# Half tiles of a pooled attention packed for maxima and weights, queries placed by one instruction, weight splits moved into the last two heads

## The diff under test

- **Maxima.** The half tile's three matmuls of 384 columns become two of 288: `k_pair` holds the high keys 0 to 575 on partitions 0 to 63 and 576 to 1151 on 64 to 127, and `qT_max` holds the 64 queries in columns 512 to 575 above and 576 to 639 below, with zeros elsewhere. Rows 64 to 127 of the result are the same queries with the other half of the keys; `finish_max` first copies these maxima across (a new DVE instruction and a wait on it). All maxima are taken from high parts alone. 14 matmuls and reductions a head in place of 15 (`MAXIMA`).
- **Weights.** `p_high` has 640 columns a key tile; SP copies the half tile's 64 low columns beside its 64 high ones (`low_moved`, 64 elements of fp16 to a piece, 1152 pieces a head). One load then serves both, two matmuls a key tile in place of three: 126 in place of 135 a head. The upper 64 rows are partial results; they are carried unscaled in `x_all` and `tail_sum`, moved by two DMAs after the last head, and added and scaled on DVE for the two last token tiles' worth of rows (`scale_tails`, `total_tails`).
- **Queries.** `qT_both` keeps low over high as they come from the turn, placed by one ACT instruction of 128 partitions. `kT_both` (high over low) times it gives the two cross products; `qT_one`, a DMA copy of the high rows over the maxima row, times `kT_one` gives high times high. SP issues three copies a pair of heads in place of one, and three a head for the keys in place of one.
- **Orders.** All `step` functions are rewritten; the k and q parts run one head earlier, the first two tiles of the next head's scores are in the step of this one.
- **Projections.** The first piece of `split_w` comes one place earlier; w_out is loaded once head 30 is scored; `high_of_w_out` and `low_of_w_out` run in the last steps of the attention, as do `exp_h` of tile 0 and all of tile 1's `project_in`.

```diff
@@ SP, load(n) @@
+                    for h in range(2):
+                        sp.dma_start(k_pair[h * HALF:(h + 1) * HALF, r, :].bitcast(fp32),
+                                     kT_both[r][0:D, h * KH:(h + 1) * KH].bitcast(fp32)).then_inc(k_paired[r], 16)
...
+                n = n - 2
+                if n.within(0, HEADS):
+                    sp.wait_ge(dve_low, n.count(lambda m: len(DVE_LO) * (m + 1)))
+                    sp.wait_ge(pool_low, n.count(lambda m: len(POOL_LO) * (m + 1)))
+                    sp.dma_start(p_high[:, r, :].rearrange("p (t c) -> p t c", c=QPAD)[:, :, SQ:QPAD],
+                                 p_low[:, r, :].rearrange("p (t c) -> p t c", c=SQ)[:, :, FULL * P:SQ],
+                                 ).then_inc(low_moved[r], 16)
...
-                    sp.dma_start(qT_high[0:D, s:s + 2, :].bitcast(fp32),
-                                 qT_high[D:P, s:s + 2, :].bitcast(fp32)).then_inc(q_doubled[s // 2], 16)
+                    if n.within(2, HEADS):
+                        sp.dma_start(qT_max[0:D, s:s + 2, 0:SQ].bitcast(fp32),
+                                     qT_both[D:P, s:s + 2, :].bitcast(fp32)).then_inc(q_doubled[s // 2], 16)
+                    sp.dma_start(qT_max[D:P, s:s + 2, SQ:QPAD].bitcast(fp32),
+                                 qT_both[D:P, s:s + 2, FULL * P:SQ].bitcast(fp32)).then_inc(q_paired[s // 2], 16)
+                    sp.dma_start(qT_one[0:D, s:s + 2, :].bitcast(fp32),
+                                 qT_both[D:P, s:s + 2, :].bitcast(fp32)).then_inc(q_paired[s // 2], 16)
...
+            sp.wait_ge(x_stored, HEADS)
+            sp.dma_start(x_more[:, :, :], x_all[HALF:P, :].rearrange("p (n j d) -> p n j d", j=QT, d=D)[:, :, FULL, :],
+                         ).then_inc(tails_moved, 16)
+            sp.dma_start(tail_more[:, :], tail_sum[HALF:P, :]).then_inc(tails_moved, 16)
@@ ACT, place_q @@
-                nc.scalar.activation(pair(qT_low, slice(0, D)), turned(slice(0, D)), ACT.Copy)
-                nc.scalar.activation(pair(qT_high, slice(D, P)), turned(slice(D, P)), ACT.Copy).then_inc(q_placed, 1)
+                nc.scalar.activation(pair(qT_both, slice(0, P)), turned(slice(0, P)), ACT.Copy).then_inc(q_placed, 1)
@@ DVE, finish_max and normalize @@
+                nc.vector.tensor_copy(chunk_max[0:HALF, m.j % 2, FULL, 2:4],
+                                      chunk_max[HALF:P, m.j % 2, FULL, 0:2]).then_inc(halves_met, 1)
+                dve.wait_ge(halves_met, m.count(lambda h: h + 1))
...
+                nc.vector.tensor_scalar(tail_sum[:, bass.ds(m.number, 1)], sums[:, FULL, D:XW], P_EPS / 2, scale,
+                                        ALU.add, ALU.mult)
@@ DVE, after the attention @@
+            def scale_tails():
+                dve.wait_ge(tails_moved, 32)
+                nc.vector.tensor_tensor(tail_total[:, :], tail_sum[0:HALF, :], tail_more[:, :],
+                                        ALU.add).then_inc(tail_totalled, 1)
+                dve.wait_ge(tail_totalled, 1)
+                nc.vector.reciprocal(tail_scale[:, :], tail_total[:, :]).then_inc(tail_scaled, 1)
+                dve.wait_ge(tail_scaled, 1)
@@ PE, score_for_max, score and weigh_values @@
+                if j < FULL:
+                    keys = kT_both[m.j % 2][:, c * CW:(c + 1) * CW]
+                else:
+                    keys = k_pair[:, m.j % 2, c * KH // 2:(c + 1) * KH // 2]
+                nc.tensor.matmul(maxima_bank(m, o)[:, 0:CW if j < FULL else KH // 2],
+                                 qT_max[:, m.j % UH, j * P:(j + 1) * P], keys,
...
-                nc.tensor.matmul(bank, kT_both[:, r, keys], qT_high[:, s, queries], start=True, stop=False)
-                last = nc.tensor.matmul(bank, kT_one[:, r, keys], qT_low[:, s, queries], start=False, stop=True)
+                nc.tensor.matmul(bank, kT_both[r][:, keys], qT_both[:, s, queries], start=True, stop=False)
+                last = nc.tensor.matmul(bank, kT_one[r][:, keys], qT_one[:, s, queries], start=False, stop=True)
...
+                if part == FULL * NCH:
+                    pe.wait_ge(low_moved[r], m.count(lambda h: 16 * (h // 2 + 1)))
...
+                    if j < FULL:
+                        low = p_low[:, r, t * SQ + j * P:t * SQ + (j + 1) * P]
+                        last = nc.tensor.matmul(sums, low, v_parts[:, r, t, D:VW], start=False, stop=(t == KT - 1))
```

More of the change, by code:

```diff
@@ L648, in _ @@
-            for t in range(KF):
-                if t % 2 == 0:
-                    act.wait_ge(wo_loaded[t // 2], 16)
-                nc.scalar.activation(wo_high[:, t, :], w_out_raw[:, t, :], ACT.Copy,
-                                     scale=g_sb[:, t:t + 1]).then_inc(wo_high_done, 1)
+                exp_full(n + 1, 0)
+                begin_projections(n, 0)
+                begin_projections(n, 10)
+                if n.j % 2 == 1:
+                    place_q(n + 3, 1)
+                exp_high(n + 1, 1)
```

442 lines of the change are left out of this document (253 added, 189 removed).

## The program it belongs to

```python
batch, n_heads, seq, head_dim = (4, 8, 1152, 64)          # d_model 512, d_ff 1024
q_pool = q.reshape(B, H, S // 2, 2, D).mean(axis=3)       # 576 queries, 1152 keys a head
scores = scale * np.matmul(q_pool, k.transpose(0, 1, 3, 2))
attn = np.exp(scores - np.max(scores, axis=-1, keepdims=True))
attn = attn / (np.sum(attn, axis=-1, keepdims=True) + 1e-09)
x = np.matmul(attn, v)                                     # then tokens x 512
h = x @ w_in
e = np.exp(h - h_max); solu = h * e / (np.sum(e) + 1e-09)
ln = (solu - mu) / np.sqrt(var + 1e-06) * g_ln
return ln @ w_out                                          # 2304 x 512
```

## Where the time went without the edit

| | us |
|---|---|
| three runs | 749.58, 749.58, 745.97 (median 749.58) |
| the profiled execution, its own time | 750.94 |
| its span (first to last instruction) | 749.1 |
| PE, PEld busy in the span | 703.1 (94%), 597.9 (80%) |
| DVE, ACT, POOL busy | 574.1 (77%), 487.7 (65%), 403.2 (54%) |
| granted clock of PE, mean | 0.985 |

### One profiled run, no edit

How to read it: one execution, slowest core, us unless ns; L and a number is a source line. 1 busy time by engine, 2 the same in 40 slices (tenths; PEclk the granted TensorE clock), 3 DMA queues, 4 the chain that set the end, 5 groups by cost and what they waited for, 6 DMA issues and landing times.

```text
span 749.1 us, 21205 instructions
## 1 busy us (share of the span) xinstructions
PE 703.1 (94%) x7496; PEld 597.9 (80%) x7496; DVE 574.1 (77%) x1109; ACT 487.7 (65%) x889; POOL 403.2 (54%) x375
## 2 busy tenths in 40 slices
PE   3799999999999999999999999979899999999996
PEld 2578888888888888888888888868688888888884
DVE  6698888988988889889888898986665656565552
ACT  3588888889888888898888878865132323222321
POOL 3587967879779778787797787551000101010000
PEclk9899999999999999999999999999999999999998
DMA  4332343224323432243245412203001010101011
GB/s 164 104 97 65 99 114 78 82 65 124 95 63 83 122 79 79 67 123 95 63 118 141 138 32 49 50 1 114 15 14 29 14 28 14 28 14 29 15 28 28
DMA packets 41893, 51.68 MB, mean 69 GB/s; under 512 B 24768, under 2 KB 24768, under 8 KB 41856
## 3 DMA queue, kind: packets, MB, share of 16 engines
q1 hardware_dynamic: 41632, 51.18, 26.2%
q10 hardware_dynamic: 224, 0.00, 0.0%
HBM read 32.51 MB, written 4.72 MB: 50 GB/s over the span
## 4 chain that ended last, share of the span: by engine, by line
PE 65%; ACT 12%; DVE 10%; issue 9%; DMA 2%; ACTq 0%; SPq 0%; DVEq 0%; POOL 0%; POOLq 0%
PE y_ps L1166 12%; PE h_ps L1044 12%; PE st_ps L989 8%; PE smax_ps L965 8%; PE st_ps L990 6%; PE pv_ps L1012 5%; PE pv_ps L1014 4%; PE pv_ps L1013 4%; ACT p_high L553 3%; ACT qT_low L539 2%; ACT qT_high L543 2%; DVE chunk_max L724 2%; ACT p_pool L573 2%; PE zt_ps L1146 2%; PE tr_ps L927 2%
## 5 line engine op out<-in xcount | busy, mean ns | idle before, releaser
L724 DVE TENSOR_REDUCE chunk_max<-smax_ps 128x1 f32<-128x384 f32 (+1 forms) x473 | 244.3, 550 | 27.3 <-PE smax_ps L965 19.8
L553 ACT ACTIVATE p_high<-st_ps 128x576 f16<-128x576 f32 x288 | 188.2, 653 | 55.9 <-PE st_ps L990 53.8
L447 POOL TENSOR_TENSOR p_low<-p_pool,p_high 128x576 f16<-128x576 f32 x128 | 172.3, 1355 | 95.0 <-ACT p_pool L573 94.9
L989 PE MATMUL st_ps<-qT_high,kT_both 128*128 128x288 f32 x576 | 183.7, 332 | 11.4 <-DVE p_low L751 6.1
L965 PE MATMUL smax_ps<-kT_both,qT_high 128*128 128x384 f32 (+1 forms) x473 | 164.2, 376 | 3.3 <-DMA qT_high<-qT_high 1.4
L1012 PE MATMUL pv_ps<-v_parts,p_high 128*128 128x65 f16 x1440 | 160.1, 195 | 4.3 <-DVE x_all L785 4.3
L990 PE MATMUL st_ps<-qT_low,kT_one 128*128 128x288 f32 x576 | 163.2, 297 | 0.0
L1013 PE MATMUL pv_ps<-v_parts,p_high 128*128 128x64 f16 x1440 | 157.9, 193 | 0.0
L1014 PE MATMUL pv_ps<-v_parts,p_low 128*128 128x65 f16 x1440 | 157.0, 194 | 0.0
L1012 PEld LDWEIGHTS pv_ps<-v_parts,p_high 128*128 128x128 f16 x1440 | 130.5, 98 | 29.6 <-issue 12.5
L989 PEld LDWEIGHTS st_ps<-qT_high,kT_both 128*128 128x128 f32 x576 | 109.4, 190 | 32.8 <-DVE p_low L751 17.6
(11 more groups left out here) (92 smaller groups left out, 1233.7 us busy)
## 6 DMA issues: line engine op xcount, KB each, us to landing
k_raw<-in_k SPq DMA_DIRECT2D x32, 288.0 KB, 3.4
q_raw<-in_q SPq DMA_DIRECT2D x16, 576.0 KB, 4.5
v_raw<-in_v SPq DMA_DIRECT2D x32, 288.0 KB, 3.3
kT_one<-kT_both SPq DMA_DIRECT2D x32, 288.0 KB, 4.3
out<-y_sb SPq DMA_DIRECT2D x36, 128.0 KB, 2.3
qT_high<-qT_high SPq DMA_DIRECT2D x15, 288.0 KB, 3.2
w_in_raw<-in_w_in SPq DMA_DIRECT2D x4, 512.0 KB, 5.1
w_out_raw<-in_w_out SPq DMA_DIRECT2D x4, 512.0 KB, 6.4
```

The source lines that it names most:

```text
L447: nc.gpsimd.tensor_tensor(weights_of(p_low, r, t), p_pool[:, s, :], weights_of(p_high, r, t), ALU.subtract).then_inc(pool_low, 1)
L553: nc.scalar.activation(weights_of(p_high, r, t).rearrange("p (g c) -> p g c", g=2), scores_of(n, t), ACT.Exp, scale=SM_SCALE)
L724: nc.vector.reduce_max(chunk_max[0:rows, m.j % 2, j, c:c + 1], maxima_bank(m, o)[0:rows, 0:CW], AX.X).then_inc(smax_reduced, 1)
L989: nc.tensor.matmul(bank, kT_both[:, r, keys], qT_high[:, s, queries], start=True, stop=False)
```

## Measured

Faster: a run takes 3.6% less time than it did.

The change made the kernel faster: 719.66 us median of 4 runs (718.47 to 725.76) against 748.55 of the kernel before on the same chip, a ratio of 0.9636 with a 95% interval of 0.9574 to 0.9697. That is 28.9 us; the prediction said 16.6 (733.0 us, range 716 to 748). The direction and the range held, the size of the main term didn't. The profiled execution took 719.07 us.

What follows compares the result with a forecast made beforehand. The prediction took no engine to be at its limit: PE, ACT and DVE pass tiles round a ring with two PSUM banks, each losing a little. Heads -18.6, start -1, transition +3 gave -16.6 from 749.58: 733.0 us, range 716 to 748.

Steps and rivals of the forecast that it cites:

- The heads: Attention heads: 0.6 us saved a head over 31 periods, -18.6 us, ends -10 and -31; wrong if period above 14.7 or below 14.0.
- the mean of the three engines: Per head: savings of PE 0.56, ACT 0.73 and DVE 0.32 us averaged to 0.54, as no engine alone sets the pace.
- The turning of the queries: Per head: PE's earlier first turn of a pair shortens ACT's wait for turned queries; a fifth of 0.28 us counted.
- The sizes per engine: Per head savings: PE 0.56 us (products 0.031 each), ACT 0.73 (0.487 a placing), DVE 0.32 net.
- POOL's work is the same and only moved: In the heads: no cost from POOL, which waits for ACT more than it is waited for.
- Rival three: New orders take waits away too; ACT's gain counts in full, its query wait goes: heads -31, 718.6 us; chance 0.09.
- Rival one: DVE alone sets the heads' pace and gets the smallest relief: heads -10, sum -8, 741.6 us; chance 0.20.
- Rival two: First maximum of even heads: queries' copy late behind 1152 pieces of 128 bytes, 1.9 us a pair, 761.5 us; chance 0.13.
- The start: First pair's queries need two ACT instructions a chunk, not three, against a copy of keys: -1 us, ends -2.5 and +2.
- The last head and the first tile: Last head to first w_out product: w_in pieces earlier +1.2, h later and w_out parts before z +1.8; together +3 us.
- 20 to 22: Sign: the first product with w_out should start 20 to 22 us after the last subtraction.
- The tails: Two DMAs, four additions and four scalings after the last division, in DVE's idle half of the projections: 0 us.

Runs made afterwards that it cites:

- pv_back: Changed kernel with the half tile's nine separate low-weight matmuls a head put back, against a tile of zeros: 764.44 us, ratio 1.0161.
- all_back: Changed kernel with nine products, three 384-column maxima and two-instruction query placing all put back, new orders kept: 779.89 us, ratio 1.0384.
- max_back: Changed kernel with the half tile's maxima again three 384-column matmuls and reductions, without the k_pair copies and the copy of maxima: 732.87 us, ratio 0.9762.
- q_back: Changed kernel with each chunk of queries placed by two ScalarE instructions of 64 partitions again, in the new place: 736.69 us, ratio 0.9810.
- split_place: Changed kernel with the last head's four w_in pieces one place later on VectorE, each behind a low part: 721.66 us, ratio 0.9627.
- the five kernels at full clock: Five follow-up kernels with the changed kernel's orders at this place; h of tile 0 ran at full clock: 21.5 us from last subtraction to first w_out product.
- dve_more: Changed kernel with three more small VectorE instructions in each head, results unused: 736.60 us, ratio 0.9845.

## Looking back

### Why the prediction came out as it did

- **The heads, -18.6, were -30.3.** This is the step that failed, and the text had named the mark: wrong if the period is below 14.0, and it is 13.96. The first error is the sum, "the mean of the three engines". Reckoned by this mean, the three parts undone one at a time should have cost about 3, 8 and 8 us; they cost 5.2, 13.2 and 17.0, 1.7 to 2.1 times as much; of these the 5.2 is near the uncertainty of several us, the others are clear of it. For PE's nine products that is 0.6 of the time they take (5.2 of 8.8), for ACT's placings 0.76 (17.0 of 22.4), where a mean counts a third.
- **How the parts add up is not shown.** One by one they sum to 35.4 us, more than the 28.9 between before and after. All three undone cost 15.4 more than pv_back with five stalls in each, not the 30.2 of the other two alone. If the stalls cost all_back what they cost pv_back (764.4 - 727.2 + 2.3 = 39.5 us), all three are worth 20.7 us together (an estimate), and some 8 us are left to the rewritten orders and the projections. Or DVE and ACT catch up while PE stands still, and the stalls hide a part of their added work. No run tells these apart.
- **The turning of the queries**, counted with a fifth of ACT's wait (0.06 us a head, 1.9 in all), cost 7.9 us when its place was undone. This is the second error, though its size is uncertain by the single heads above.
- **The sizes per engine** were right for ACT (a placing takes 498 ns, 487 were used) and PE (0.03 us a product), and wrong for DVE. Its net gain of 0.32 us a head is 10 us, and its busy time fell by 3.2 (574.1 to 570.9). "POOL's work is the same and only moved" left out that moved work can hold DVE up: the time by which its subtractions from SBUF and the new copy run over their shortest grew from 6.5 to 20.9 us (last section). The new copy takes 295 ns in the mean, where 0.17 us was taken.
- **Rival three's** 718.6 us lie nearest, and its mechanism is borne out in part: most of ACT's gain counts, and its wait for queries went. But it gives nothing for the products with v and the maxima, which cost 5.2 and 13.2 us when undone. The case against it, that three engines still meet at two banks, was right (ACT waits 36.8 us for scores, 34.0 before) and no bar: such waits stay while the period falls.
- **Rival one** (DVE alone sets the pace, 741.6) fell for the kernel before: the heads gained 30.3 us with 3.2 us less of DVE's time. After the change it comes nearer: DVE is busy 93% and added time is paid for.
- **Rival two** (queries late behind 1152 pieces) fell: their copy landed in 3.3 us and no maximum of an even head waited for it, and without the pieces nothing was won (721.8 us). So the reading of small pieces that left 733 us holds here, and not the one that gave 761.5.
- **The start**, -1, was -1.65. The copy of the keys was waited for (5.12 us in the chain at 16.23, where it had been taken as hidden by reductions); without it, in max_back, the first exp comes 1.6 us earlier still. The gain was put down to ScalarE's fewer instructions, but with them back, in q_back, the first exp comes at 28.31, not later than 28.55. So something else in the new orders made the start shorter, and it stays open what.
- **The last head and the first tile**, +3, were +2.97 by two errors that cancel: -1.87 where +1.2 stood, since the last head was shortened like the others, and the pieces' new place saved some 0.6 us (split_place) where it was to cost; +4.84 where +1.8 stood. That the sum comes to +2.97 is luck, since 2.65 of the 4.84 are the lower clock that this execution met: in the five kernels at full clock the stretch is 21.5 us, +2.2, inside the "20 to 22" of the text, and h begins 1.8 us after the subtraction where 1.6 was predicted. Even there the six parts of w_out, which "fill" a wait, stood in line: moved into the idle time ahead they gave 2.3 back.
- **The tails**, 0: the stretch to the end became 2.87 shorter, 1.6 by the clock of the first y (7.32 to 5.72); the rest was not taken apart. DVE waited 0.56 us for their transfer. No cost of theirs is seen, which is what was predicted; they were not tried by themselves.

### What to carry to other kernels

In a ring of engines that all wait for each other a little, don't take the mean of the engines' savings: here each part, undone alone, was worth 0.5 to 0.8 of the engines' time that it added. Such worths need not add up; the sum of the three was above the whole gain. When work moves on POOL, look for DVE instructions of varying length beside it. A loop whose body fills the engine's instruction blocks can have a cliff: count the instructions between its jumps, watch the number of instruction transfers in the profile, and before you believe that an edit of the body costs something, run it with the loop at another place. Where an engine idles ahead of a late result, put the split of later weights in front of that result, but leave every producer of a transfer where it was.

### What the hardware showed unexpectedly

- The five stalls of 3.0 to 4.7 us at the jump back, by where the loop lies; each cost some 9 us with the lower clock behind it.
- The subtraction from SBUF by the same DVE instruction took longer after the change, 1007 ns in the mean against 848, while the one from PSUM stayed at 750 (756 before). The trace shows what it waits for. Its shortest is 746 ns. Of the 64, 44 begin while a POOL instruction runs, and none of these ends less than 0.61 us after that instruction's end; the 28 that take 902 to 1756 ns all end 0.61 to 0.62 us after it. The new copy of maxima (SBUF to SBUF, shortest 164 ns) behaves alike: the nine that take 340 ns and more, up to 1224, end 0.02 to 0.03 us after such an end. Before, 16 of 64 subtractions took over 0.9 us, all 0.61 to 0.62 us behind a POOL instruction. Over the shortest length this makes 6.5 us before, 16.7 + 4.2 = 20.9 after, and 32.4 in dve_more. The subtraction that reads PSUM isn't held up: 11 of its 96 run under a POOL instruction from start to end, and none takes over 759 ns:

```profile
L817 DVE TENSOR_TENSOR p_low<-st_ps,p_high 128x576 f16<-128x576 f32 x96 | 72.0, 750 | 8.5 <-ACT st_ps L614 7.4
...
L813 DVE TENSOR_TENSOR p_low<-p_dve,p_high 128x576 f16<-128x576 f32 x64 | 64.4, 1007 | 1.4 <-ACT p_dve L626 1.4
...
L787 DVE TENSOR_REDUCE chunk_max<-smax_ps 128x1 f32<-128x288 f32 x64 | 28.4, 445 | 2.2 <-PE smax_ps L1070 2.2
...
L795 DVE COPY chunk_max<-chunk_max 64x2 f32<-64x2 f32 x32 | 9.4, 295 | 1.1
...
L596 ACT ACTIVATE qT<-tr_ps 128x384 fp32r<-128x384 f32 x46 | 22.9, 498 | 3.9 <-PE tr_ps L1039 3.2
```

A reduction of 288 columns is in the same rows, 445 ns busy where 384 take 552. What orders of POOL's work that leave DVE free would be worth was not tried.
